# First transfers on one queue in order of use, value means by thirds, and a new order of the first three tiles

### What is the reference?

```python
# q, k, v: (2, 8, 768, 64) f32;  block, window = 32, 16
k_sum = k.reshape(B, H, nb, block, D).max(axis=3)
v_sum = v.reshape(B, H, nb, block, D).mean(axis=3)
scores_l = scale * q @ k.T                       # kept where |i - j| < window
scores_s = scale * q @ k_sum.T + log(block)
a = softmax(concat([masked scores_l, scores_s]))
x = a @ concat([v, v_sum])                       # (1536, 512) after the heads are joined
# mixture of experts: 8 experts, d_ff 1024, top 2, noisy gate
# then: g = s * relu(x @ w_in)**2 + b;  out = g @ w_out   (d_ff 2048)
```

### What does the change do?

- Batch 0's values go on SyncE's queue, in three transfers of four windows (the last of three windows and the two pieces of the last window), behind batch 0's keys, the first half of its queries and the identity. ScalarE issues no load any more. The masks go ahead of the keys.
- The second half of batch 0's queries, and all of batch 1, are issued only when batch 0's values have landed.
- The mean products are done by thirds as the transfers land. The third r now takes windows 4r to 4r+3, and the selection matrix is laid out for that.
- VectorE writes the mean rows into windows 0 and 1 by one operation each, and the first values product begins when window 0 has them. GpSimd copies window 0 to windows 2 and 3.
- TensorE's first three tiles have another order, and ScalarE's copies of the turned outputs of tiles 0 and 1 stand behind its copy of the turned probabilities. There are 39 unused products instead of 50.

```diff
--- before.py
+++ after.py
@@ -91,7 +91,7 @@
 MASK_ROWS = HALF + 5
 MEAN_BANKS = ((6, 7), (2, 1))
 KEY_SUMS_AT = (2, 3, 3, 4)
-MEANS_BY_DVE = (4, 1)
+COPIED = (4, 1)
 
 
 def row_tiles(rows):
@@ -266,16 +266,17 @@
 
         id_in, c_in, m_in, g_in = sem("id_in"), sem("c_in"), sem("m_in"), sem("g_in")
         rows_copied = sem("rows_copied")
-        n_in, v_rest_in = sem("n_in"), sem("v_rest_in")
+        n_in = sem("n_in")
+        v_third = [sem(f"v_third{i}") for i in range(HPT)]
         k_in = [[sem(f"k_in{b}_{p}") for p in range(PAIRS)] for b in range(B)]
         q_in = [[sem(f"q_in{b}_{half}") for half in range(2)] for b in range(B)]
-        v_in = [sem(f"v_in{b}") for b in range(B)]
+        v_in = sem("v_in")
 
         masks_ready, ksum_ready, init_ready = sem("masks_ready"), sem("ksum_ready"), sem("init_ready")
         win_ready, pool_win_ready, sums_ready = sem("win_ready"), sem("pool_win_ready"), sem("sums_ready")
         amean_ready, tri_ready = sem("amean_ready"), sem("tri_ready")
-        means_done, vs_ready, sel_ready, rows_done, rows_ready = (sem("means_done"), sem("vs_ready"), sem("sel_ready"),
-                                                                 sem("rows_done"), sem("rows_ready"))
+        means_done, vs_ready, rows_done, rows_ready = (sem("means_done"), sem("vs_ready"), sem("rows_done"),
+                                                       sem("rows_ready"))
         means_in = [[sem(f"means_in{b}_{part}") for part in range(2)] for b in range(B)]
         scores_done, nb_ready, exps_done = sem("scores_done"), sem("nb_ready"), sem("exps_done")
         turned, probT_even, probT_odd = sem("turned"), sem("probT_even"), sem("probT_odd")
@@ -385,15 +386,18 @@
         @block.sync
         def _(sp):
             sp.dma_start(cst[:, :], consts[:, P:]).then_inc(c_in, 16)
+            sp.dma_start(msk[0:80, :], masks[0:80, 0:4 * P]).then_inc(m_in, 16)
             load_keys(sp, 0)
-            sp.dma_start(msk[0:80, :], masks[0:80, 0:4 * P]).then_inc(m_in, 16)
             load_queries(sp, 0, 0)
             sp.dma_start(ident[:, :], consts[:, 0:P]).then_inc(id_in, 16)
-            load_windows(sp, 0, 0, HPB // 2, v_in[0])
+            for i in range(HPT):
+                load_windows(sp, 0, i * KD, min((i + 1) * KD, HPB - 1), v_third[i])
+            load_last_window(sp, 0, v_third[HPT - 1])
+            sp.dma_start(wg[:, :, :], w_gate.rearrange("(k p) e -> p k e", p=P)).then_inc(g_in, 16)
+            sp.wait_ge(v_third[HPT - 1], 48)
             load_queries(sp, 0, 1)
-            sp.dma_start(wg[:, :, :], w_gate.rearrange("(k p) e -> p k e", p=P)).then_inc(g_in, 16)
-            load_windows(sp, 1, 0, HPB - 1, v_in[1])
-            load_last_window(sp, 1, v_in[1])
+            load_windows(sp, 1, 0, HPB - 1, v_in)
+            load_last_window(sp, 1, v_in)
             load_keys(sp, 1)
             load_queries(sp, 1, 0)
             load_queries(sp, 1, 1)
@@ -568,11 +572,12 @@
                                        ALU.mult).then_inc(pool_win_ready, 1)
 
             def spread_means(b):
-                pool.wait_ge(rows_ready, b + 1)
+                pool.wait_ge(rows_ready, 1 if b == 0 else 3)
                 if b == 0:
                     pool.wait_ge(pool_win_ready, 4)
-                    pool.tensor_copy(v_all[0][SUMS:COLS, 2:4, :], v_all[0][SUMS:COLS, 0:2, :]).then_inc(rows_copied, 1)
-                for part, (fro, to) in enumerate(((MEANS_BY_DVE[b], 6), (6, HPB))):
+                    pool.tensor_copy(v_all[0][SUMS:COLS, 2:4, :],
+                                     v_all[0][SUMS:COLS, 0, :].unsqueeze(1).broadcast_to([NSUM, 2, DM])).then_inc(rows_copied, 1)
+                for part, (fro, to) in enumerate(((COPIED[b], 6), (6, HPB))):
                     pool.dma_start(v_all[b][SUMS:COLS, fro:to, :],
                                    v_all[b][SUMS:COLS, 0, :].unsqueeze(1).broadcast_to([NSUM, to - fro, DM])
                                    ).then_inc(means_in[b][part], 16)
@@ -730,9 +735,6 @@
 
             act.wait_ge(init_ready, 2)
             act.activation(gate[:, :], zrow[:, 0:NT], ACT.Copy)
-            act.wait_ge(k_in[0][PAIRS - 2], 16)
-            load_windows(act, 0, HPB // 2, HPB - 1, v_rest_in)
-            load_last_window(act, 0, v_rest_in)
             key_windows(0)
             key_windows(1)
             exps(0)
@@ -740,11 +742,14 @@
             for s in range(NT):
                 if s == 1:
                     exps(2)
-                if s >= 1:
+                    act.wait_ge(pv_done, 1)
+                if s >= 3:
                     x_to_logits(s)
                 act.wait_ge(turned, 2 * s + 2)
                 act.activation(probT[0:COLS, 4:8, :], ps[0:COLS, 5, :].rearrange("p (h n) -> p h n", n=P),
                                ACT.Copy).then_inc(probT_odd, 1)
+                if s in (1, 2):
+                    x_to_logits(s)
                 if s == 3:
                     copy_means(1)
                 if s in ends:
@@ -937,17 +942,17 @@
 
             def select_rows():
                 dve.wait_ge(id_in, 16)
-                dve.tensor_copy(sel[:, 0:NSUM].rearrange("p (c m) -> p c m", m=NSUM // KD),
-                                ident[:, :].rearrange("p (c m) -> p c m", c=KD)[:, :, 0:NSUM // KD]).then_inc(sel_ready, 1)
+                for r in range(HPT):
+                    dve.tensor_copy(sel[:, 2 * KD * r:2 * KD * (r + 1)].rearrange("p (c i) -> p c i", i=2),
+                                    ident[:, :].rearrange("p (c m) -> p c m", c=KD)[:, :, 2 * r:2 * r + 2])
 
             def copy_means(b):
                 dve.wait_ge(means_done, b + 1)
                 dve.tensor_copy(vs_sb[:, :], ps[:, MEAN_BANKS[b][0], :]).then_inc(vs_ready, 1)
 
-            def mean_rows(b, at, to):
+            def mean_rows(b, w):
                 dve.wait_ge(rows_done, b + 1)
-                dve.tensor_copy(v_all[b][SUMS:COLS, at:to, :], bc(ps[SUMS:COLS, MEAN_BANKS[b][1], :], to - at, 1)
-                                ).then_inc(rows_ready, 1)
+                dve.tensor_copy(v_all[b][SUMS:COLS, w, :], ps[SUMS:COLS, MEAN_BANKS[b][1], :]).then_inc(rows_ready, 1)
 
             def split_first(i):
                 dve.wait_ge(early_hi, i + 1)
@@ -1061,11 +1066,11 @@
                 dve.tensor_copy(pos_i[:, at:to, :], pos_f[:, at:to, :]).then_inc(pos_ready, 1)
 
             mean_weights()
+            masks_to_bf16()
             for p in range(PAIRS):
                 summary(0, p)
             key_sums(0)
             key_sums(1)
-            masks_to_bf16()
             select_rows()
             maxima(0)
             token_numbers()
@@ -1079,16 +1084,17 @@
                 dve.wait_ge(turned, 2 * s + 1)
                 dve.tensor_copy(probT[0:COLS, 0:4, :], ps[0:COLS, 4, :].rearrange("p (h n) -> p h n", n=P)).then_inc(probT_even, 1)
                 if s == 0:
+                    copy_means(0)
                     maxima(2)
-                    copy_means(0)
-                    mean_rows(0, 0, 2)
+                    mean_rows(0, 0)
+                    mean_rows(0, 1)
                 for p in range(PAIRS):
                     if s == KEY_SUMS_AT[p]:
                         summary(1, p)
                 if s in (TPB - 2, TPB - 1):
                     key_sums(s + 2)
                 if s == 4:
-                    mean_rows(1, 0, 1)
+                    mean_rows(1, 0)
                 if s == NT - 1:
                     route_top(2)
                     route_chosen(2)
@@ -1379,7 +1385,7 @@
                 if s == TPB - 1:
                     pe.wait_ge(vs_ready, 2)
                 if s == TPB:
-                    pe.wait_ge(rows_ready, 2)
+                    pe.wait_ge(rows_ready, 3)
                 kind = 1 if tt == 0 else 2 if tt == TPB - 1 else 0
                 banks = [ps[:, 2 * (s % 2) + a, :] for a in range(2)]
                 for a in range(2):
@@ -1393,23 +1399,19 @@
                                        start=False, stop=True, skip_group_check=True)
                 mm.then_inc(scores_done, 1)
 
-            def means(b):
+            def mean_third(b, r):
                 if b == 0:
                     pe.wait_ge(amean_ready, 1)
-                if b == 0:
-                    pe.wait_ge(v_in[0], 16)
-                    pe.wait_ge(v_rest_in, 48)
+                    pe.wait_ge(v_third[r], 48 if r == HPT - 1 else 16)
                 else:
-                    pe.wait_ge(v_in[1], 48)
-                for r in range(HPT):
-                    for c in range(KD):
-                        mm = pe.matmul(ps[c * 32:c * 32 + 32, MEAN_BANKS[b][0], :], amean[0:WKEYS, r, :], v_all[b][0:WKEYS, c * HPT + r, :],
-                                       start=(r == 0), stop=(r == HPT - 1), skip_group_check=True)
-                mm.then_inc(means_done, 1)
+                    pe.wait_ge(v_in, 48)
+                for c in range(KD):
```

(57 more changed lines are left out.)

### What does the profiler show before the change?

One profiled execution on the slowest core, in us unless ns is written; L12 is line 12 of the kernel. 1 busy time (PEld: TensorE's weight loads), 2 busy tenths in 40 slices (PEclk: granted clock), 3 DMA queues, 4 the chain that ended last, 5 costly groups with the idle time before them and its releaser, 6 DMA issues.

```text
span 715.2 us, 10452 instructions
## 1 busy us (share of the span) xinstructions
PE 690.0 (96%) x4062; PEld 574.0 (80%) x4065; DVE 262.3 (37%) x551; ACT 215.7 (30%) x499; POOL 307.4 (43%) x278
## 2 busy tenths in 40 slices
PE   7888979999999999999999999999999999999998
PEld 3466668798878888888989898888888888888886
DVE  5448447713141221412121226746504245042330
ACT  2448646322031220312222212312314123241221
POOL 1424632486988668398888751602012020100000
PEclk9999777999999999999999999999999999999999
DMA  9995431399979579294899698951012010100001
GB/s 252 234 271 184 169 121 66 133 348 400 375 275 372 209 247 376 85 395 145 291 330 329 245 311 323 348 210 42 19 44 74 1 49 11 44 15 1 0 1 59
DMA packets 55966, 132.34 MB, mean 185 GB/s; under 512 B 8712, under 2 KB 11016, under 8 KB 55920
## 3 DMA queue, kind: packets, MB, share of 16 engines
q0 software_dynamic: 28144, 82.77, 32.8%
q1 hardware_dynamic: 27155, 47.77, 20.6%
q10 hardware_dynamic: 621, 1.18, 0.7%
HBM read 104.79 MB, written 25.97 MB: 183 GB/s over the span
## 4 chain that ended last, share of the span: by engine, by line
PE 91%; issue 3%; DMA 2%; POOL 1%; DVE 1%; ACT 1%; SPq 0%; POOLq 0%; DVEq 0%
PE ps L380 26%; PE ps L382 26%; PE ps L381 26%; PE ps L1531 2%; PE ps L1391 2%; PE ps L1447 2%; PE ps L1464 2%; PE ps L1419 1%; DMA v_all<-v_all 1%; PE ps L1427 1%; PE ps L1456 1%; PE ps L1669 1%; PE ps L1386 1%; POOL kwin L567 1%; POOL x_sorted L582 1%
## 5 line engine op out<-in xcount | busy, mean ns | idle before, releaser
L546 POOL TENSOR_TENSOR w_lo<-w_raw,w_hi 128x1024 fp32r<-128x1024 f32 x56 | 134.0, 2416 | 19.5 <-DMA w_hi<-in_w_pieces_dram 18.6
L967 DVE SCALAR_TENSOR_TENSOR h_lo<-ps,h_hi 128x448 fp32r<-128x448 f32 (+2 forms) x64 | 36.8, 574 | 198.9 <-ACT h_hi L704 197.4
L380 PE MATMUL ps<-x_hi,w_hi 128*128 128x448 f32 (+2 forms) x256 | 88.2, 345 | 0.0
L381 PE MATMUL ps<-x_lo,w_hi 128*128 128x448 f32 (+2 forms) x256 | 88.0, 344 | 0.0
L382 PE MATMUL ps<-x_hi,w_lo 128*128 128x448 f32 (+2 forms) x256 | 88.0, 344 | 0.0
L380 PE MATMUL ps<-w_hi,h_hi 128*128 128x512 f32 x216 | 86.8, 402 | 0.0
L704 ACT ACTIVATE h_hi<-ps 128x448 fp32r<-128x448 f32 (+2 forms) x64 | 32.3, 505 | 180.3 <-PE ps L382 176.5
L382 PE MATMUL ps<-w_hi,h_lo 128*128 128x512 f32 x216 | 84.6, 391 | 0.0
L381 PE MATMUL ps<-w_lo,h_hi 128*128 128x512 f32 x216 | 84.5, 391 | 0.0
L1313 DVE SCALAR_TENSOR_TENSOR sqr<-relu,sbb 128x512 f32<-128x512 f32 x48 | 36.2, 754 | 112.9 <-ACT relu L838 112.2
L381 PE MATMUL ps<-y_lo,w_hi 128*128 128x512 f32 (+1 forms) x200 | 76.1, 381 | 0.0
(11 more groups left out here) (227 smaller groups left out, 1132.2 us busy)
## 6 DMA issues: line engine op xcount, KB each, us to landing
w_raw<-in_w_pieces_dram POOLq DMA_DIRECT2D x56, 512.0 KB, 13.7
w_hi<-in_w_pieces_dram POOLq DMA_DIRECT2D x56, 512.0 KB, 14.3
xb<-x_sorted SPq DMA_DIRECT2D x25, 256.0 KB, 8.0
y_sorted<-ysb SPq DMA_DIRECT2D x25, 256.0 KB
x_sorted<-zrow SPq DMA_DIRECT2D x7, 896.0 KB, 14.7
w_raw<-in_w_pieces_dram SPq DMA_DIRECT2D x8, 512.0 KB, 5.3
w_hi<-in_w_in_dram POOLq DMA_DIRECT2D x8, 512.0 KB, 6.9
w_raw<-in_w_in_dram SPq DMA_DIRECT2D x8, 512.0 KB, 8.7
```

Source lines behind the costliest of these rows:

```text
L380: pe.matmul(acc, l_hi, r_hi, start=start, stop=False, skip_group_check=True)
L381: pe.matmul(acc, l_hi, r_lo, start=False, stop=False, skip_group_check=True)
L546: pool.tensor_tensor(piece(w_lo, slot, k), piece(w_raw, slot, k), piece(w_hi, slot, k).bitcast(F32), ALU.subtract).then_inc(pieces_split, 1)
L967: dve.scalar_tensor_tensor(out=lo[:, at, i % FT, 0:rows], in0=ps[:, i % FT, 0:rows], scalar=0.0, in1=hi[:, at, i % FT, 0:rows].bitcast(F32 ...
```

### How fast was the old version?

| | before |
|---|---|
| median of 3 runs | 717.12 us (715.64 to 720.95) |
| the profiled execution's own time | 716.9 us |
| its span | 715.2 us |
| TensorE matmul busy | 690.0 us (96%) |
| VectorE, ScalarE, GpSimd busy | 262.3, 215.7, 307.4 us |
| mean granted TensorE clock | 0.979 |
| DMA, mean over the span | 185 GB/s |

### What was expected?

The prediction took the full DMA engines to bound the first 50 us, with TensorE running ahead until it needs them. A 4.5 us lead less 1.5 gives 3 us, so 717.1 - 3 = 714.0 us, range 709 to 719.

### Faster or slower?

New time over old: 1.0049, so close to no change.

| | before | after |
|---|---|---|
| median | 716.38 us (39 runs, 711.54 to 720.95) | 719.72 us (39 runs, 716.25 to 723.46) |
| ratio | | 1.0049, 95% interval 1.0035 to 1.0062 |
| the profiled execution's own time | 716.9 us | 717.36 us |
| its span | 715.2 us | 715.3 us |
| TensorE busy | 690.0 us | 690.3 us |

The kernel became slower by 0.49%, 3.5 us of 716.4. One kernel's executions spread over 7 to 9 us.

What follows compares the result with a forecast made beforehand.

Steps and rivals of the forecast that it cites:

- The values land near 21 us instead of 24.5, and the first values product moves by 4 to 5 us: Batch 0's loads: about 5.0 MB at 258 GB/s, 19.5 us plus about 2 of start; means 4 to 5 us earlier.
- The copied mean rows land near 36: Mean-row copy awaited by the third values product (40.83 us before): starts 4 to 5 us earlier, so lands near 36.
- Holding batch 1 takes back 1 to 2 us, by the window and key-sum work of tile 6: Batch 1 held, DMA engines empty about 2 us: keys 1 to 2 us later, tile 6 loses 1 to 2 us of lead.
- The new order saves fractions of a microsecond: TensorE's first three tiles: the new order saves fractions of a microsecond at each.
- Later work shifts whole, its 5.07 us stop near 98 us included, and behind 120 us TensorE is dense, so the lead reaches the end: After the first tiles: a dependence chain shifts whole, then TensorE is dense, so 3 us of lead should reach the end.
- The other way, in which batch 1's keys and queries bind tiles 4 to 6 and a low clock lasts longer, gives 720: Tiles 4 to 6 bound by batch 1's loads, thinner work lowering the clock for longer: 720 us; no separate chance given.
- +4.5 - 1.5: Whole kernel: 4.5 us of lead from earlier loads, less 1.5 us taken back at tile 6, leaving 3 us gained.

### Why was the prediction wrong?

The kernel was forecast at 714 us, 3 us faster; it became 3.5 us slower (719.72 against 716.38 us, ratio 1.0049).

**The main cause is a stop of VectorE at batch 1's keys, together with the wait on SyncE that holds these keys back.** The changed kernel issues the second half of batch 0's queries and all of batch 1 only when batch 0's values have landed. VectorE works in the order of its program, and its first summary of batch 1's keys stands ahead of its normalisation of tile 2 (the third tile of 128 tokens). It waited 3.75 us for them there: tile 2's values product had ended at 37.87 us, and the normalisation came at 41.30. Without that wait on SyncE, all else as changed, the kernel took 717.4 us, a ratio of 0.9999: 0.50% or 3.6 us back. With the wait kept but the summary moved behind that normalisation, it took 716.7 us, a ratio of 0.9993. Each of the two edits alone gives back the whole loss, and both gains are clear of their noise of some 2 us. The traces show the same: from tile 0's normalisation to tile 3's it takes 19.45 us in the kernel before, 22.81 in the changed one, 20.74 without the hold and 19.54 with the summary moved. The hold is not all of the stop, since without it VectorE still waited 3.14 us. What the moved summary gains where nothing is held back was not tried.

Step by step, as the forecast had it:

- *The values land near 21 us instead of 24.5, and the first values product moves by 4 to 5 us.* Right: the values landed at 20.84, and the product started at 25.85 instead of 30.64.
- *The copied mean rows land near 36.* Right: the third tile's product started at 36.00 instead of 40.83.
- *Holding batch 1 takes back 1 to 2 us, by the window and key-sum work of tile 6.* This step failed, in its path and in its size. The hold cost 3.6 us with the products as changed (0.50%), and 4.4 us with the loop of the values product as it was before (1.0031 against 0.9969). The forecast had the keys reach GpSimd 1 to 2 us later than in the kernel before; they came earlier, at 43.85 instead of 45.55 us (41.44 without the hold). But they did not come earlier by as much as the rest, and that is what it missed. It looked for the user of the keys in tile 6, while the first user in VectorE's order was the summary in tile 2, and there the new lead became waiting. And TensorE, busy for 2.29 us of the 4 before, was granted 0.50 of its clock from 42 to 45 us, the lower of its two levels (1.2 GHz), where it had the full 2.4 GHz without the hold: two groups of transposes took 3.0 us (1.11 + 1.91) instead of 1.7 (0.66 + 1.04). The kernel before had 0.50 there too, so that clock is a gain missed and no new loss.
- *The new order saves fractions of a microsecond.* This step failed, too. The diff also turned the loop of the values product, so that eight products with the same output rows follow each other, and it was not priced. A tile's products then take 1.90 instead of 1.15 us, 24.1 instead of 16.5 us over the attention. That loop alone, turned in the kernel before, cost 0.47% (720.6 us, 1.0021 to 1.0073). In the changed kernel, turning it back gave 0.18%, as the saved time was waited away at the keys, and with the hold gone as well 0.30%; neither can be told from nothing. The new tile order also spends some of the lead at tile 1: VectorE reads tile 0's logits before it normalises tile 1, and TensorE now computes these logits behind tile 1's values product, so VectorE idled for 3.00 us and a lead of 4.1 us at tile 0 (27.86 against 31.92) was 1.7 at tile 1 (34.61 against 36.34). The copied rows of tile 2 had kept the lead, and its product started 4.8 us earlier again. What this order costs by itself was not tried.
- *Later work shifts whole, its 5.07 us stop near 98 us included, and behind 120 us TensorE is dense, so the lead reaches the end.* The second half is right: in all eight profiles the span behind the first expert product is 596.5 to 597.1 us, whether that product came at 113.3 or at 118.7. The first half failed. In the profile of the kernel without hold and with the old loop, a lead of 4.2 us at tile 3 and 4.4 at tile 8 (85.34 against 89.75 us) was 1.9 at tile 10 (105.56 against 107.43) and 1.9 at the first expert product.
- *The other way, in which batch 1's keys and queries bind tiles 4 to 6 and a low clock lasts longer, gives 720.* The time came out at 719.7 us, but that is half luck. The keys did bind, in tile 2 and not in tiles 4 to 6; the clock from 40 to 45 us was 0.68, no lower than the 0.66 of the kernel before; and the turned loop, which the forecast did not price, took its part.

The ledger, in the order: the kernel without hold and with the old loop is 2.2 us faster than before (0.9969), the hold adds 4.4 us (1.0031), the loop adds 1.3 us (1.0049). Each term carries about 2 us of uncertainty, so the first two can be told from zero and the third cannot. Where the forecast had +4.5 - 1.5, the runs have +2.2 - 4.4 - 1.3. Why the rest is worth 2.2 and not 4.5 us was not tested. In its one profile the 2.5 us are lost between tile 8 and tile 10, where TensorE's granted clock from 80 to 100 us was 0.56 against 0.68 before; VectorE waited for the keys there too, 2.56 us, ahead of tile 2.

The Trainium skill, on the page "TensorE: Matmul & The Clock Gate", section "Packing small matmuls — row/col tiling", says that matmuls whose outputs lie in different groups of PSUM partitions run concurrently, and that matmuls start strictly in program order. The traces agree with both: where neighbours write different halves of the 128 output rows the attention's 384 values matmuls are busy for 16.5 us, in runs of the same half for 24.1, which they would not be if the engine put halves next to each other by itself.

### What carries over to other kernels?

Before a transfer is held back, find its first user in each engine's program order, not in the algorithm's: an in-order engine that waits there delays everything written behind it, and an earlier start elsewhere only lengthens that wait. A lead has to be followed to the next transfer that everyone needs, and where an engine must wait for it, put the work that others depend on ahead of it. Compare two profiles by distances from a common operation, as the start alone differed by 1 to 2 us here. Read a diff's loop nests as closely as its loads: the order of small matmuls decides whether they overlap.

### What did the runs show of the hardware?

- Small products with 64 output rows overlap with the next one when it writes the other 64 rows: 1.15 us for a tile's 16 products against 1.90 us. They need not share the head, that is the output columns (16.6 us over the attention with different heads as neighbours, 16.5 with the same).
- The recorded duration of one matmul hides this (mean 250 ns where they overlap, 232 where they do not); the busy time of the group shows it.
- The granted clock from 42 to 45 us, and how busy TensorE had been from 38 to 42: 2.29 us of 4 (changed) and 2.67 (before) came ahead of 0.50, 3.57 (no hold) and 4.00 (summary moved) ahead of 1.00.
- At a granted clock of 0.50 the overlapping products of a tile took 1.98 us, those with the halves apart 3.31 us, against 1.15 and 1.90 at 1.00.
- The first normalisation came up to 1.6 us apart in profiles of kernels that differ in nothing ahead of it but the head order of one group of products (31.92 and 30.30 us).
